# Channel attention and two MLPs: K and Q rows loaded in connected pairs, and a shorter warm-up

## The edit

All of K and Q comes in pairs of rows, apart from rows 0 and 1, which come singly, and the short last chunk. A pair now covers 256 tokens that lie together in memory, of which each partition takes two neighbours; the same tokens of K and Q still meet. The wait on a whole chunk becomes a wait on a pair. The warm-up has six products instead of eight, and its operand is the constant 1.0 that the preamble writes, so that TensorE waits for no engine before it. The norms, the product for 1/|q| and the transposition each stand two rows further forward among the last 16 score products.

```diff
-    NORM_AT, QINV_AT, TRANSPOSE_AT = 3, 8, 14
+    NORM_AT, QINV_AT, TRANSPOSE_AT = 1, 6, 12
...
-    PAIRED = 3
-    WARM = 8
+    PAIRED = LAST
+    REST_BEHIND = 3
+    WARM = 6
...
+    def token_block(src, c, r, rows):
+        first = (c * GROUP + r) * P
+        return src[first:first + rows * P, :].rearrange("(p r) c -> p r c", p=P)
...
+        row_loaded = [sem(f"row_loaded{r}") for r in range(2)]
...
-        chunk_loaded = [sem(f"chunk_loaded{i}") for i in range(KQ_LOADS)]
+        head_loaded = sem("head_loaded")
...
-            k_rows = k[0:ROWS * P, :].rearrange("(p r) c -> p r c", p=P)
-            q_rows = q[0:ROWS * P, :].rearrange("(p r) c -> p r c", p=P)
-
             def load_rows(c, r, rows, side, loaded):
-                src = (k_rows, q_rows)[side]
                 sp.dma_start(chunks[c][:, side, r:r + rows, :],
-                             src[:, c * GROUP + r:c * GROUP + r + rows, :]).then_inc(loaded, 16)
+                             token_block((k, q)[side], c, r, rows)).then_inc(loaded, 16)
...
-            for c in range(PAIRED):
+            for r in range(2):
+                load_rows(0, r, 1, 0, row_loaded[r])
+            load_rows(0, 2, 2, 0, pair_loaded[0][1])
+            for c in range(1, PAIRED):
                 for i in range(GROUP // 2):
-                    for side in range(2 if c > 0 else 1):
+                    for side in range(2):
                         load_rows(c, 2 * i, 2, side, pair_loaded[c][i])
-            for c in range(PAIRED, KQ_LOADS):
-                rows = GROUP if c < LAST else LAST_ROWS - 1
-                for side in range(2):
-                    load_rows(c, 0, rows, side, chunk_loaded[c])
-                if c == PAIRED:
+                if c == REST_BEHIND:
                     for side, src in ((0, k), (1, q)):
                         sp.dma_start(chunks[LAST][0:REST, side, LAST_ROWS, :], src[ROWS * P:TOKENS, :]).then_inc(rest_loaded, 16)
+            for side in range(2):
+                load_rows(LAST, 0, LAST_ROWS - 1, side, head_loaded)
...
-            q_rows = q[0:ROWS * P, :].rearrange("(p r) c -> p r c", p=P)
-            for i in range(GROUP // 2):
-                rows = slice(2 * i, 2 * i + 2)
-                act.dma_start(chunks[0][:, 1, rows, :], q_rows[:, rows, :]).then_inc(pair_loaded[0][i], 16)
+            for r in range(2):
+                act.dma_start(chunks[0][:, 1, r:r + 1, :], token_block(q, 0, r, 1)).then_inc(row_loaded[r], 16)
+            act.dma_start(chunks[0][:, 1, 2:4, :], token_block(q, 0, 2, 2)).then_inc(pair_loaded[0][1], 16)
...
-            act.wait_ge(pair_loaded[0][0], 32)
+            for r in range(2):
+                act.wait_ge(row_loaded[r], 32)
...
-                act.wait_ge(pair_loaded[c][r // 2] if c < PAIRED else chunk_loaded[c], 32)
+                act.wait_ge(pair_loaded[c][r // 2] if c < PAIRED else head_loaded, 32)
...
-            pe.wait_ge(consts_ready, 1)
+            one = nc.const_aps.tensor(1.0, (P, P))
             for i in range(WARM):
-                nc.tensor.matmul(bank_x[1][:, 0:P], ones[:, :], ones[:, :], start=True, stop=True)
+                nc.tensor.matmul(bank_x[1][:, 0:P], one, one, start=True, stop=True)
             for c in range(SPLIT):
                 for r in range(GROUP):
-                    if c >= PAIRED:
-                        pe.wait_ge(chunk_loaded[c], 32)
+                    if (c, r) in ((0, 0), (0, 1)):
+                        pe.wait_ge(row_loaded[r], 32)
                     elif r % 2 == 0:
                         pe.wait_ge(pair_loaded[c][r // 2], 32)
...
-                if r == 0:
-                    pe.wait_ge(chunk_loaded[c], 32)
+                if r % 2 == 0 and c < LAST:
+                    pe.wait_ge(pair_loaded[c][r // 2], 32)
+                if (c, r) == (LAST, 0):
+                    pe.wait_ge(head_loaded, 32)
```

## The computation

```python
def _attn_ref(q, k, v, tau):                       # q, k, v: 1 x 6080 x 256, float32
    qn = q / (np.linalg.norm(q, axis=1, keepdims=True) + 1e-06)
    kn = k / (np.linalg.norm(k, axis=1, keepdims=True) + 1e-06)
    s = kn.transpose(0, 2, 1) @ qn / tau           # 256 x 256, a sum over all tokens
    s = s - s.max(-1, keepdims=True)
    a = np.exp(s)
    a /= a.sum(-1, keepdims=True) + 1e-09
    return (v @ a).astype(np.float32)
...
x = _attn_ref(q, k, v, tau)                        # then two MLPs, 256 -> 2048 -> 256
h = x @ w_in1;  r = np.maximum(h, 0.0);  x = (r * r) @ w_out1
h = x @ w_in2;  y = (h * np.clip(h + 3.0, 0.0, 6.0) / 6.0) @ w_out2
```

## The kernel as it stood

| what | value |
|---|---|
| median of 3 runs | 1038.36 us (1038.21 to 1038.97) |
| profiled execution: time, span | 1038.66 us, 1036.8 us |
| TensorE busy in the span | 1032.3 us (100%) |
| VectorE, ScalarE busy | 787.2 us (76%), 728.5 us (70%) |
| chain that ended last, share of TensorE | 99% |
| score products (L856), first start to last end | 4.75 to 48.19 us |

### Its profile

One profiled execution on the slowest core, in us unless ns is written; L12 is line 12 of the kernel. 1 busy time (PEld: TensorE's weight loads), 2 busy tenths in 40 slices (PEclk: granted clock), 3 DMA queues, 4 the chain that ended last, 5 costly groups with the idle time before them and its releaser, 6 DMA issues.

```text
span 1036.8 us, 13694 instructions
## 1 busy us (share of the span) xinstructions
PE 1032.3 (100%) x4590; PEld 860.9 (83%) x4590; DVE 787.2 (76%) x1241; ACT 728.5 (70%) x1278; POOL 0.9 (0%) x8
## 2 busy tenths in 40 slices
PE   9999999999999999999999999999999999999998
PEld 8878888888888888888888888888888888888887
DVE  6999877667667667668888978877877877876765
ACT  6797787677667667667877757666757657666654
POOL 0000000000000000000000000000000000000000
PEclk9999999999999999999999999999999999999999
DMA  9910020110101101102131101001011010000101
GB/s 356 328 42 0 2 82 1 41 41 1 41 1 41 39 1 41 61 0 68 46 102 43 48 1 41 21 22 41 1 42 41 1 38 28 14 1 1 41 1 39
DMA packets 21862, 46.63 MB, mean 45 GB/s; under 512 B 1824, under 2 KB 10912, under 8 KB 21792
## 3 DMA queue, kind: packets, MB, share of 16 engines
q1 hardware_dynamic: 21360, 45.10, 12.3%
q10 hardware_dynamic: 432, 0.66, 0.2%
HBM read 33.29 MB, written 12.45 MB: 44 GB/s over the span
## 4 chain that ended last, share of the span: by engine, by line
PE 99%; ACT 0%; issue 0%; POOL 0%; ACTq 0%; POOLq 0%
PE sums L948 17%; PE sums L947 17%; PE sums L949 17%; PE bank_x L922 8%; PE bank_x L923 8%; PE bank_x L924 8%; PE bank_y L923 4%; PE bank_y L924 4%; PE bank_y L922 4%; PE sums L856 4%; PE bank_z L922 2%; PE bank_z L924 2%; PE bank_z L923 2%; PE bank_x L875 0%; PE sums L870 0%; PE sums L865 0%
## 5 line engine op out<-in xcount | busy, mean ns | idle before, releaser
L707 DVE SCALAR_TENSOR_TENSOR g_lo<-work,g_hi 128x512 fp32r<-128x512 f32 (+1 forms) x384 | 261.5, 682 | 52.0 <-ACT g_hi L436 46.3
L948 PE MATMUL sums<-g_lo,wo_hi 128*128 128x512 f32 (+1 forms) x768 | 297.6, 387 | 0.0
L947 PE MATMUL sums<-g_hi,wo_hi 128*128 128x512 f32 (+1 forms) x768 | 297.5, 387 | 0.0
L949 PE MATMUL sums<-g_hi,wo_lo 128*128 128x512 f32 (+1 forms) x768 | 297.2, 387 | 0.0
L423 ACT ACTIVATE work<-work 128x512 f32<-128x512 f32 (+1 forms) x192 | 120.0, 625 | 226.4 <-DVE work L680 180.2
L436 ACT ACTIVATE g_hi<-work 128x512 fp32r<-128x512 f32 (+1 forms) x384 | 235.6, 625 | 23.8 <-DVE work L700 13.4
L949 PEld LDWEIGHTS sums<-g_hi,wo_lo 128*128 128x128 f32 x768 | 144.2, 188 | 28.5
L947 PEld LDWEIGHTS sums<-g_hi,wo_hi 128*128 128x128 f32 x768 | 144.2, 188 | 28.5 <-DVE g_lo L707 0.3
L948 PEld LDWEIGHTS sums<-g_lo,wo_hi 128*128 128x128 f32 x768 | 144.2, 188 | 28.0
L680 DVE TENSOR_TENSOR work<-bank_x,work 128x512 f32<-128x512 f32 (+1 forms) x96 | 65.1, 678 | 79.0 <-PE bank_x L924 45.1
L700 DVE SCALAR_TENSOR_TENSOR work<-work 128x512 f32<-128x512 f32 x144 | 98.2, 682 | 11.0 <-ACT work L423 2.1
(11 more groups left out here) (147 smaller groups left out, 1356.2 us busy)
## 6 DMA issues: line engine op xcount, KB each, us to landing
work<-vT SPq DMA_DIRECT2D x5, 1024.0 KB, 5.2
yT<-work SPq DMA_DIRECT2D x10, 512.0 KB, 2.9
work<-yT SPq DMA_DIRECT2D x5, 1024.0 KB, 5.2
outT<-work SPq DMA_DIRECT2D x10, 512.0 KB, 2.6
early<-k SPq DMA_DIRECT2D x8, 512.0 KB, 12.2
early<-q SPq DMA_DIRECT2D x8, 512.0 KB, 13.9
work<-w_in SPq DMA_DIRECT2D x4, 512.0 KB, 11.5
early<-w_out SPq DMA_DIRECT2D x4, 512.0 KB, 12.1
```

The costliest lines, as they stand in the source:

```text
L707: nc.vector.scalar_tensor_tensor(out=g_lo[:, kk, 0:w], in0=gate_t[:, kk, 0:w], scalar=(1.0 if n < HALF_N else 1.0 / 6.0), in1=g_hi[:, kk, ...
L947: nc.tensor.matmul(out, w_hi, a_hi, start=first, stop=False)
L948: nc.tensor.matmul(out, w_hi, a_lo, start=False, stop=False)
L949: ins = nc.tensor.matmul(out, w_lo, a_hi, start=False, stop=final)
```

## Forecast, written ahead of the run

TensorE was taken to bound the changed stretch, its 166 passes running to 41.45 us without a recorded wait. An earlier start and a shorter tail summed to 0.4 to 0.7 us gained: 1037.8 us, range 1037.0 to 1039.4.

## Timing with the edit

The edit hardly moved the run time (+0.16%).

The changed kernel takes 1040.28 us (median of 16 runs, 1039.73 to 1041.9), the kernel before 1038.61 us in the 16 runs beside it (1037.99 to 1039.44): 1.67 us more, a ratio of 1.0016 with a 95% interval of 1.0009 to 1.0023. (The 1038.36 us of the table before is the median of three earlier runs.) The profiled execution took 1039.79 us with a span of 1037.9 us, one of the fastest of the 16, so its trace has 1.13 us of the loss to show (1039.79 − 1038.66).

A forecast was written before the change was run, and what follows sets the result against it.

The forecast's parts named there:

- follows fa_lo: First MLP product: it follows VectorE's fa_lo, which ends at 58.46 us before; an earlier norm moves that too.
- the tail: Behind the scores: VectorE's squares end near 39.85 us, TensorE reaches the norms at about 40.0, hardly a stall left.
- wait for chunk 6: In VectorE's chain of squares: this 0.62 us wait disappears with pairs, ending the chain near 39.85 us.
- The start: TensorE's first scores: 0.75 us earlier, worth about 0.4 us, or 0.6 us if the clock rises with the earlier warm-up.
- The head start: First score product at 4.0 us, 0.75 us earlier, since single rows need half of those bytes first.
- the lower clock: TensorE passes before 6.0 us take 567 to 735 ns instead of 380; work moved there goes at half rate.
- The rival that was feared: Gap behind the warm-up delays the clock's rise some 4 us: 2 us lost, 1039.8 us; slower by over 0.2%: 0.06.

## Afterwards

### Why the prediction was wrong

The forecast was 1037.8 us with a range of 1037.0 to 1039.4, 0.4 to 0.7 us gained; measured was 1040.28 us, 1.67 us lost.

**Main cause.** Rows 0 and 1 as single loads make the loading fall behind at the head, and the norms (the small product of the summed squares), moved forward, turn lateness of the loads into waits of TensorE. In the changed kernel's trace the loads move 262 to 317 GB/s between 4 and 7 us (395 to 406 before), the 64 odd last tokens land 1.24 us later, VectorE's squares end at 41.02 us instead of 40.45, and TensorE waits for them. With a pair at the head and the norms back in their places, and everything else of the change kept, the kernel took 1038.82 us beside 1038.77 us for the kernel before, against 1040.28 us for the whole change beside 1038.61. With one of the two undone it took 1039.53 us (the pair) and 1039.78 us (the norms back); these are between the two, but neither is told from the whole change by its time alone. The single rows alone on the kernel before took 1039.47 us, 0.70 us more (ratio 1.0009, interval 1.0000 to 1.0018).

**The account, by the two traces.** From the first pass of the second pair of rows (rows 2 and 3) to the norms, TensorE has 34.10 us and 158 passes before (7.19 to 41.29 us), 33.84 us and 154 passes after (7.24 to 41.08). At 0.216 us a pass the four fewer should save 0.86 us and saved 0.26: 0.60 us are a wait for the squares. From the norms to 1/|q| both have ten passes, but 3.05 us before and 3.78 us after: 0.73 us are a wait. The stretch from there to the first MLP product is 0.19 us shorter once its four more passes are taken off. That is a wait for fa_lo, the last part of the MLP's first weights: the product starts 0.66 us behind the last two passes ahead of it before, and 0.47 us after. With 0.05 us from the start that is 0.05 + 0.60 + 0.73 − 0.19 = 1.19 us, which is what the first MLP product came later. It follows fa_lo by 0.10 to 0.11 us in both traces, as was said; but fa_lo comes later with the norms.

**The step that failed: the tail.** It was said that VectorE's chain of squares would lose its 0.62 us wait for chunk 6 of K and Q and end near 39.85 us, so that hardly a wait is left at the norms. The wait for chunk 6 did go: VectorE runs its 17 additions without one from 18.09 us. But the chain starts only when the odd last tokens are in, and it took these to land when they did before. They came 1.24 us later, VectorE has no wait behind them that could absorb it, and 0.62 us saved against 1.24 us of later start made 41.02 us instead of 40.45. Right was the arithmetic inside the chain, wrong that its first link stood still while the loads ahead of it were cut anew. With a pair at the head, the norms still forward, the odd tokens landed at 15.20 us (15.17 before) and the squares ended at 40.13 us, near what was said.

**The second wait was not seen at all.** Between the norms and 1/|q| ScalarE must make a root, and in its order two copies of vT (the transposed V) stand ahead of it. vT landed in time before; after, it held ScalarE for 1.12 us until 41.85, and the root came at 42.91 us instead of 42.27. This wait does not need the single rows: with a pair at the head and the norms forward, vT held ScalarE until 40.99 us and TensorE waited 0.49 us before 1/|q|. That the two-row loads make vT late is argued from their rate, 388 GB/s against 410, and not measured apart: with four-row loads back for chunks 3 to 10 (409 GB/s) vT no longer held ScalarE, but the head of that execution loaded later still, TensorE waited 0.69 us for the squares, and the kernel took 1039.86 us. The Trainium skill, DMA: Bandwidth & Descriptors, section Bandwidth, has larger transfers come nearer to the peak rate, in a table of transfers issued from GpSimd. The traces agree in the direction, with 388 GB/s for loads of 256 KB and 410 for 512 KB from SyncE; both lie above the table's 341 GB/s for 1 MB.

**The start.** The head start was forecast well (first score product at 3.72 us; 4.0 was said), and so was that much of it would be lost at the lower clock. That the second pair of rows would be there in time was taken for granted, from the 6.03 us of before; it landed at 7.22 us, TensorE waited for it, and the second pair's first pass began at 7.24 us against 7.19 before. A gain of 0.4 us was 0.05 us lost. The two kernels with a pair at the head, the same as each other up to the norms, show what a head start without that wait is worth: they start at 4.12 and 4.06 us and reach the second pair's first pass at 6.62 and 7.10 us, 0.57 and 0.09 us ahead of before, as their passes became fast at about 5.5 and 6.7 us.

**The rival that was feared.** It was said that a gap of half a microsecond behind the shorter warm-up might delay the rise of the clock, at a cost of 2 us. In the changed kernel's trace hardly a gap opened: the warm-up's records end at 3.68 us and the scores start at 3.72. The passes became fast at about 5.8 us in it and at about 6.1 us before, so this was not the loss. In the two kernels with a pair at the head there was a gap, 0.44 and 0.39 us, and the passes became fast 0.6 us earlier and 0.6 us later than before; a cost near 2 us shows in neither.

**What stays open.** Why the engines are not full at the head with single rows. The same pieces from the old, scattered places were no faster (227 to 244 GB/s from 4 to 6 us, 1040.37 us), so it isn't the connected blocks. Nor does the issuing hold it up: by 5.2 us of the changed kernel's trace loads of 2.5 MB had been issued, and 0.9 MB had moved by 5 us. Whether it is the size of the pieces, their number or their split over two queues wasn't tried apart. Nor is it shown that the forward norms cost anything when the loads are timely: alone on the kernel before they took 0.28 us more, with an interval of 0.9995 to 1.0013. The profiled execution of the change shows 1.13 us of a median loss of 1.67; kernels with the same single rows had their second pair at 7.08 to 7.62 us in other traces, so a part of the rest may be that scatter, which is argued and not measured.

### What to carry to other kernels

Smaller first loads bring the first operand earlier, but judge them by when the second and the last operand land: here 1 us won at the first product was gone before the ninth pass. Before a consumer is moved forward in the order of a full engine, follow each of its producers back to the load that starts them, and to what stands ahead in the producers' own order; a saturated chain passes on all of a late start. Work in front of a join is slack: two rows less of it made the lateness visible as waits.

### What the runs showed of the hardware

TensorE's clock rose at quite different times from one kernel's profile to the next: score passes were fast from the first one at 4.49 us with single rows on the kernel before, from about 6.1 us in the kernel before itself, and still slow (634 ns) at 6.9 us in the kernel that differed from it only behind 39 us. The granted clock reads 1.00 in all these slices; the lower of the two levels (1.2 and 2.4 GHz) shows only in passes that take about 0.43 us from start to start instead of 0.217. The Trainium skill, TensorE: Matmul & The Clock Gate, Part 1, says that the number of slow matmuls at a kernel's start differs between runs of one kernel; the last two profiles, of kernels that are the same up to 39 us, agree, with three slow score passes in one and six in the other. A saving of half a microsecond at the start is therefore hard to see in single traces.

Loading at the head also clusters by how it is cut. Summed over 3 to 8 us it is about 1,980 KB in the kernel before (1,940 KB with only the norms moved), about 1,790 and 1,830 KB in the two kernels with pairs at the head from connected blocks, and 1,500 to 1,670 KB in the five kernels with single rows.
